# Layer two of a two-layer MLP: the first product as seven block products, weights brought in per step

## The edit

Layer two is done in three parts of 768 tokens, and in each over 8 steps of two blocks of 128 hidden units. In a step, h is a 2 x 2 block matrix (two blocks of hidden units by two halves of 384 tokens), the product of a 2 x 2 block matrix of weights (A, each block 128 units by 256 of the width) and one of x (B, each 256 of the width by 384 tokens). It is computed as seven products in place of eight: P1 = A11 B11, P2 = A12 B21, P3 = S4 B22, P4 = A22 T4, P5 = S1 T1, P6 = S2 T2, P7 = S3 T3. The S are sums of weight blocks, made by GpSimd for each step; the T are sums of x blocks, made by VectorE once for 768 tokens. Two PSUM banks, A (P1, P6, P7, P4) and B (P5, P3, then P2), take the products; ScalarE copies the intermediate values to SBUF and VectorE adds them. The weights of each step come from HBM while others are computed, and are split by ScalarE and VectorE in each step (so three times in all), in place of once for the whole layer. The second product takes g as the stationary operand as before, now into six banks of 128 tokens.

Tiles per step: W_raw is 128 x (8 x 2 x 128), O_raw 128 x (2 x 512), a half of h 128 x 384.

```diff
+            def sums(n):
+                unit = lambda name: W_raw[n % 2][:, W_UNIT[name]]
+                pool.wait_ge(W_in[n % 2], 48 * (n // 2 + 1))
+                nc.gpsimd.tensor_tensor(unit("S1"), unit("A21"), unit("A22"), ALU.add).then_inc(S_done, 1)
+                nc.gpsimd.tensor_tensor(unit("S3"), unit("A11"), unit("A21"), ALU.subtract).then_inc(S_done, 1)
...
+            def W_high(n, part):
+                units = slice(1, 4) if part == 0 else slice(4, 8)
...
+                nc.scalar.activation(W_hi[n % 2][:, units.start - 1:units.stop - 1], W_raw[n % 2][:, units],
+                                     ACT.Copy).then_inc(W_hi_done, 1)
...
+            for n in range(NSTEP):
+                st, j = n // NJ, n % NJ
+                leave = n > 0 and j == 0
+                take_p(n, "P1")
+                take_p(n, "P5")
+                take_p(n, "P6")
+                if leave:
+                    take_z(st - 1, 3)
+                if n + 1 < NSTEP:
+                    W_high(n + 1, 0)
+                mish(n, "C12")
+                G_high(n, "C12")
+                take_p(n, "P7")
+                if leave:
+                    take_z(st - 1, 5)
+                if n + 1 < NSTEP:
+                    W_high(n + 1, 1)
+                mish(n, "C22")
+                O_high(n)
+                G_high(n, "C22")
+                if n == 0:
+                    take_y(TILES - 1)
+                mish(n, "C21")
+                mish(n, "C11")
+                G_high(n, "C21")
+                G_high(n, "C11")
...
+            def W_lower(n):
+                dve.wait_ge(W_hi_done, 2 * n + 2)
+                nc.vector.tensor_tensor(W_lo[n % 2][:, 1:8], W_raw[n % 2][:, 1:8], W_hi[n % 2][:].bitcast(F32),
+                                        ALU.subtract).then_inc(W_ready, 1)
...
+            for n in range(NSTEP):
...
+                sum12(n)
+                if leave:
+                    take_z(st - 1, 4)
+                G_lower(n, "C12")
+                sum22(n)
...
+                sum11(n)
+                G_lower(n, "C22")
+                if leave:
+                    take_z(st - 1, 0)
+                O_lower(n)
+                G_lower(n, "C21")
+                G_lower(n, "C11")
+                if leave:
+                    take_z(st - 1, 2)
+                if n + 1 < NSTEP:
+                    W_lower(n + 1)
+                if st + 1 < NS:
+                    for name in X_T_AT.get(j, ()):
+                        X_sum(st + 1, name)
+                    for name in X_LO_AT.get(j, ()):
+                        X_lower(st + 1, name)
...
+            def product(n, name):
+                st, j = n // NJ, n % NJ
+                a, b = PRODUCT[name]
+                if name == "P1":
+                    pe.wait_ge(W_ready, n + 1)
+                    if n:
+                        pe.wait_ge(bank_a_taken, 4 * n)
+                elif name == "P6":
+                    pe.wait_ge(bank_a_taken, 4 * n + 1)
+                elif name == "P7":
+                    pe.wait_ge(bank_a_taken, 4 * n + 2)
+                elif name == "P4":
+                    pe.wait_ge(bank_a_taken, 4 * n + 3)
+                elif name == "P5" and n:
+                    pe.wait_ge(c11_done, n)
+                elif name == "P3":
+                    pe.wait_ge(p5_taken, n + 1)
+                elif name == "P2":
+                    pe.wait_ge(c12_done, n + 1)
...
+                for i in range(2):
+                    for m, (w, x) in enumerate(((w_hi_part, hi), (w_hi_part, lo), (w_lo_part, hi))):
+                        last = nc.tensor.matmul(BANK_A if on_a else BANK_B, w[:, i, :], x[:, i, :],
...
+            def down(n, i):
...
+                if i == 3:
+                    pe.wait_ge(O_ready, n + 1)
+                    pe.wait_ge(G_ready, 4 * n + 2)
+                elif i == 0:
+                    pe.wait_ge(G_ready, 4 * n + 4)
...
+                for f in range(2):
+                    for m, (a, w) in enumerate(((0, O_hi), (0, O_lo), (1, O_hi))):
+                        last = nc.tensor.matmul(Z[i], G[n % 2][:, f, a, cols], w[n % 3][:, f, :],
...
+            for n in range(1, NSTEP):
+                product(n, "P1")
+                down(n - 1, 3)
+                product(n, "P5")
+                product(n, "P6")
+                down(n - 1, 4)
+                product(n, "P3")
+                down(n - 1, 5)
+                product(n, "P7")
+                down(n - 1, 0)
+                product(n, "P2")
+                product(n, "P4")
+                down(n - 1, 1)
+                down(n - 1, 2)
```

More of the change, by code:

```diff
@@ L14 @@
 XPASS = 3
-LAG_A, LAG_B = 3, 4
-HA, HB = 2, 4
+LAG_A = 3
+HA = 2
+HALF_T = 384
 WARM_UP = 2
@@ L95, in linear_attention_moe_kernel @@
         kinv, _ = place("kinv", [P, NP, 1])
+        chunk = lambda u: weights + u * DM * 4
+        both = lambda name, shape, at: (place(name + "_raw", shape, F32, at)[0], place(name, shape, F32R, at)[0])
+        x_at = ((chunk(0), chunk(16)), (chunk(53), g_at))
+        w_at = ((xhi_at[1], shared), (chunk(11), chunk(26)))
+        o_at = (chunk(22), chunk(33), chunk(49))
+        X_hi = [place(f"X{i}_hi", [P, 7, 2, HALF_T], F32R, x_at[i][0])[0] for i in range(2)]
+        T_raw, T_lo = zip(*[both(f"T{i}", [P, 4, 2, HALF_T], x_at[i][1]) for i in range(2)])
+        W_hi = [place(f"W{i}_hi", [P, 7, 2, P], F32R, w_at[i][0])[0] for i in range(2)]
+        W_raw, W_lo = zip(*[both(f"W{i}", [P, 8, 2, P], w_at[i][1]) for i in range(2)])
+        O_hi = [place(f"O{i}_hi", [P, 2, DM], F32R, o_at[i])[0] for i in range(3)]
+        O_raw, O_lo = zip(*[both(f"O{i}", [P, 2, DM], o_at[i] + 2 * DM * 4) for i in range(3)])
+        G = [place(f"G{i}", [P, 2, 2, SUPER], F32R, chunk(37 + 6 * i))[0] for i in range(2)]
+        hbuf, _ = place("hbuf", [P, 2, SUPER], F32, chunk(30))
+        cbuf, _ = place("cbuf", [P, 4, HALF_T], F32, xhi_at[0])
         s_col, _ = place("s_col", [P, 1])
@@ L131, in xlo_tile, with x_half, x_raw, x_low @@
             return xlo[:, i, TILE * T:TILE * T + w]
-        def last_rows(i):
-            return xy[:, 2 * i:2 * i + 2, FULL * TILE:N]
+        X_UNIT = {name: i for i, name in enumerate(("B11", "T1", "T2", "B22", "T3", "B21", "T4"))}
+        T_UNIT = {name: i for i, name in enumerate(("T1", "T2", "T3", "T4"))}
+        B_PART = {"B11": (0, 0), "B12": (0, 1), "B21": (1, 0), "B22": (1, 1)}
+        W_UNIT = {name: i for i, name in enumerate(("A21", "A11", "A12", "A22", "S1", "S2", "S3", "S4"))}
+        PRODUCT = {"P1": ("A11", "B11"), "P2": ("A12", "B21"), "P3": ("S4", "B22"), "P4": ("A22", "T4"),
+                   "P5": ("S1", "T1"), "P6": ("S2", "T2"), "P7": ("S3", "T3")}
+        def x_half(tensor, st, name):
+            rows, half = B_PART[name]
+            at = SUPER * st + HALF_T * half
+            return tensor[:, 2 * rows:2 * rows + 2, at:at + HALF_T]
+        def x_raw(st, name):
+            return T_raw[st % 2][:, T_UNIT[name]] if name in T_UNIT else x_half(xy, st, name)
+        def x_low(st, name):
+            return T_lo[st % 2][:, T_UNIT[name]] if name in T_UNIT else x_half(xlo, st, name)
+        def x_high(st, name):
+            return X_hi[st % 2][:, X_UNIT[name]]
+        def staged(st, i):
+            at = SUPER * st + 2 * P * (i // 2)
+            return xy[:, 2 * (i % 2):2 * (i % 2) + 2, at:at + 2 * P]
+        def out_rows(st, i):
+            src, j = divmod(CH * st + i, TILE // P)
+            w = LAST if src == FULL else TILE
+            return out[TILE * src:TILE * src + w, :].rearrange("(r j) m -> j r m", j=w // P)[j]
+        H_PART = {"C11": (0, 0), "C12": (0, 1), "C21": (1, 0), "C22": (1, 1)}
+        ORDER = (3, 4, 5, 0, 1, 2)
+        ACT_BANKS, DVE_BANKS = (3, 5, 1), (4, 0, 2)
+        def h_half(name):
+            f, half = H_PART[name]
+            return hbuf[:, f, HALF_T * half:HALF_T * (half + 1)]
+        def g_half(n, name, part):
+            f, half = H_PART[name]
+            return G[n % 2][:, f, part, HALF_T * half:HALF_T * (half + 1)]
+        def w_in_cols(a, f):
+            return a[:, f // GF, :, f % GF * P:(f % GF + 1) * P]
         class Unit:
@@ L291, in load_v, with load_win @@
                     sp.dma_start(n.v[:, h, :, 0:D], v_u[n.u, :, h]).then_inc(v_in, 16)
[L293 to L302, removed]
-                    sp.wait_ge(y_ready, KC * TILES)
-                rows = wout_rows(layer, i)
-                sp.dma_start(wout_raw[:, rows, :], w_out_d[layer][:, rows, :]).then_inc(wout_in[i], 16)
+            def load_win(i):
+                sp.dma_start(win_part(win_raw, i), w_in_d[0][:, :, win_cols(i)]).then_inc(
+                    win_first if i == 'first' else win_in[i], 16)
@@ new lines, in load_wout, with load_W @@
+            def load_wout(i):
+                rows = wout_rows(i)
+                sp.dma_start(wout_raw[:, rows, :], w_out_d[0][:, rows, :]).then_inc(
+                    wout_first if i == 'first' else wout_in[i], 16)
```

(144 more changed lines are left out.)

332 lines of the change are left out of this document (185 added, 147 removed).

## The program it belongs to

```python
n_tokens, d_model, d_ff = (2304, 512, 2048)

def _moe_ref(x, w_in, w_out, s, b):          # layer one
    h = x @ w_in
    r = np.maximum(h, 0.0)
    g = s * (r * r) + b
    return (g @ w_out).astype(np.float32)

def _moe2_ref(x, w_in, w_out):               # layer two
    h = x @ w_in
    sp = np.where(h > 20.0, h, np.log1p(np.exp(np.minimum(h, 20.0))))
    g = h * np.tanh(sp)                      # Mish
    return (g @ w_out).astype(np.float32)
```

## Baseline

| | |
|---|---|
| time, median of 3 runs | 849.15 us (849.07 to 849.89) |
| the profiled execution's own time | 849.01 us |
| its span | 847.2 us |
| TensorE (PE) busy | 838.6 us, 99% |
| TensorE weight loads (PEld) busy | 700.4 us, 83% |
| VectorE (DVE) busy | 325.0 us, 38% |
| ScalarE (ACT) busy | 287.2 us, 34% |
| GpSimd (POOL) busy | 22.2 us, 3% |
| granted TensorE clock | 1.0 |
| chain that ended last, by engine | PE 97%, DVE 1%, DMA 1% |
| the same by line | up, L867, 47%; down_a, L885, 24%; down_b, L904, 23% |

### Its profile

The page is one execution under the profiler, slowest core; times in us unless marked ns, Lnnn a source line. Parts: engine busy times, 40 slices in busy tenths (PEclk is TensorE's granted clock), DMA queues, the critical chain, the costliest instruction groups (busy, mean ns, idle before and its releaser), DMA issues.

```text
span 847.2 us, 10137 instructions
## 1 busy us (share of the span) xinstructions
PE 838.6 (99%) x4318; PEld 700.4 (83%) x4318; DVE 325.0 (38%) x512; ACT 287.2 (34%) x463; POOL 22.2 (3%) x31
## 2 busy tenths in 40 slices
PE   7999999999999999999999999999999999999998
PEld 5788888888888889988888888898888888888886
DVE  6887656554445446433454311121111111111111
ACT  6655333332332334333444322232222232222221
POOL 5100000000000000000000000000000000000000
PEclk9999999999999999999999999999999999999999
DMA  9922201121111000012221000100000010001001
GB/s 261 337 55 66 44 22 23 38 46 30 35 35 35 14 13 13 13 51 100 100 100 50 1 1 1 51 1 0 26 1 1 0 50 1 0 1 50 1 0 50
DMA packets 58572, 36.30 MB, mean 43 GB/s; under 512 B 44704, under 2 KB 48800, under 8 KB 58528
## 3 DMA queue, kind: packets, MB, share of 16 engines
q1 hardware_dynamic: 57568, 34.55, 14.2%
q10 hardware_dynamic: 960, 1.11, 0.5%
HBM read 30.93 MB, written 4.72 MB: 42 GB/s over the span
## 4 chain that ended last, share of the span: by engine, by line
PE 97%; DVE 1%; DMA 1%; POOL 0%; SPq 0%; issue 0%; DVEq 0%
PE banks L867 47%; PE banks L885 24%; PE banks L904 23%; PE banks L848 2%; PE banks L822 1%; PE banks L835 1%; DMA q_raw<-in_q_dram 1%; DVE qmax L626 0%; DVE qsum L644 0%; POOL xy L382 0%; DVE kneg L582 0%; DVE ksum L594 0%; SPq L267 0%; DVE xy L586 0%; DVE xy L698 0%
## 5 line engine op out<-in xcount | busy, mean ns | idle before, releaser
L867 PE MATMUL banks<-xhi,win_hi 128*128 128x512 f32 (+1 forms) x640 | 240.5, 376 | 0.0
L867 PE MATMUL banks<-xhi,win_lo 128*128 128x512 f32 (+1 forms) x640 | 235.7, 368 | 0.0
L867 PE MATMUL banks<-xlo,win_hi 128*128 128x512 f32 (+1 forms) x640 | 235.6, 368 | 0.0
L904 PE MATMUL banks<-wout_hi,g 128*128 128x512 f32 x576 | 190.0, 389 | 0.0
L885 PE MATMUL banks<-g,wout_hi 128*128 128x512 f32 (+1 forms) x640 | 183.2, 371 | 0.0
L776 DVE TENSOR_TENSOR g<-g_raw,g 128x512 fp32r<-128x512 f32 (+1 forms) x80 | 51.1, 639 | 302.1 <-ACT g L558 302.1
L867 PEld LDWEIGHTS banks<-xhi,win_hi 128*128 128x128 f32 x640 | 120.7, 189 | 22.4 <-issue 1.0
L867 PEld LDWEIGHTS banks<-xlo,win_hi 128*128 128x128 f32 x640 | 120.7, 189 | 22.0 <-issue 1.0
L867 PEld LDWEIGHTS banks<-xhi,win_lo 128*128 128x128 f32 x640 | 120.6, 188 | 20.2
L554 ACT ACTIVATE g_raw<-banks 128x512 f32<-128x512 f32 (+1 forms) x80 | 44.3, 554 | 262.1 <-PE banks L904 257.0
L885 PEld LDWEIGHTS banks<-g,wout_hi 128*128 128x128 f32 x640 | 115.1, 189 | 20.0
(11 more groups left out here) (74 smaller groups left out, 382.4 us busy)
## 6 DMA issues: line engine op xcount, KB each, us to landing
win_raw<-in_moe_w_in_dram SPq DMA_DIRECT2D x7, 1024.0 KB, 7.0
wout_raw<-in_moe_w_out_dram SPq DMA_DIRECT2D x7, 1024.0 KB, 6.3
out_dram<-xy SPq DMA_DIRECT2D x18, 256.0 KB, 2.6
kbuf<-in_k_dram SPq DMA_DIRECT2D x24, 144.0 KB, 3.2
g_flat<-in_v_dram SPq DMA_DIRECT2D x24, 144.0 KB, 3.3
g_flat<-in_v_dram SPq DMA_DIRECT2D x4, 288.0 KB, 9.8
win_raw<-in_moe_w_in_dram SPq DMA_DIRECT2D x2, 512.0 KB, 12.0
wout_raw<-in_moe_w_out_dram SPq DMA_DIRECT2D x2, 512.0 KB, 8.6
```

Of the source, the lines that this page charges most:

```text
L867: last = nc.tensor.matmul(Hb[c % ring][:, 0:w], a[:, i, cols], m, start=(i == 0 and n == 0), stop=(i == KC - 1 and n == XPASS - 1))
L904: last = nc.tensor.matmul(Y[i][:, :], g[:, slot(c), a, rows], m[:, f, :], start=(f == 0 and n == 0), stop=(f == FC - 1 and n == XPASS - 1))
```

## Expected

The prediction took TensorE to bound the kernel where the change acts: 849 us, less 22 us of TensorE work, plus 62 us of stalls waiting for the weight subtraction, gives 889 us, range 873 to 904.

## On the chip

The edit cost 4.3% of the run time.

| | before | after |
|---|---|---|
| time, median (lowest to highest) | 849.52 us (849.07 to 850.14) | 886.4 us (885.52 to 887.37) |
| ratio to before, 95% interval | | 1.0434 (1.0416 to 1.0452) |
| span of the profiled execution | 847.2 us | 885.5 us |
| PE busy | 838.6 us, 99% | 834.2 us, 94% |
| DVE, ACT, POOL busy | 325.0, 287.2, 22.2 us | 449.5, 382.5, 113.4 us |

The account below looks back on a forecast made before the run.

Parts of the forecast that it names:

- TensorE has 22 us less to do: Layer two's first product goes from about 196 us of matmuls to about 174 us; the second product keeps its 864.
- The weight subtraction stalls every step by 2.7 us: Before P1 in each of 23 steps, TensorE waits for VectorE's late weight subtraction: 2.7 us each, 62 us in all.
- the sum of 5.4 us from the end of P4 to P1: ScalarE's backlog, Mish and copies, then VectorE's last subtractions and 0.1 us of hand-overs: 5.4 us, against 2.7 us of cover.
- 23 alike steps, and up to 2 us more for those that empty the output banks: Layer two: 2.7 us stall in each of 23 steps; two bank-emptying steps pay up to 2 us more, some hidden.
- Loads and GpSimd's sums have room: In layer two's steps, loads and GpSimd's sums have over half a step of room.
- The strongest way to the other side: Weight subtraction ends under the matmuls, nothing stalls, the 22 us stand: 827 us; faster by over 0.2% had chance 0.07.

## Looking back

### Why the prediction was right

It said 889 us (873 to 904), slower with a chance of 0.91; the change made the kernel 4.3% slower, 886.4 us against 849.5.

The main cause: in each step of layer two, TensorE's first product P1 waits until VectorE has split all the weights of that step, and VectorE does this 2.02 us subtraction last, behind all its work for the step before. TensorE is idle 44.3 us in 23 such waits. With this one instruction moved forward, behind the second of VectorE's sums, nothing else changed, the kernel took 833.25 us: 53 us less, and 1.9% less than the kernel before.

Step by step:

- TensorE has 22 us less to do: the direction was right, the size was 6 us too large. With the waits gone the gain is 849.2 - 833.3 = 16 us. (By the prediction's own spacings the first product before is 197 us and not 196, which would have made the forecast gain 23.) The seven products were sized rightly; an eighth added to the kernel without waits cost 23.8 us. The prediction took 0.227 us for each of the second product's 864 matmuls, measured where all matmuls had 512 columns; between 384-column ones they take 0.2305 us, 3 us in all: the first nine behind a change of width are 231 ns apart, later ones 227. It happens in the old kernel as well when only the width of its first product is cut to 384 columns. A further 2 us are 384-column matmuls at 0.175 us on average and not 0.173, and 1.2 us are idle time in two waits near the start of layer two.
- The weight subtraction stalls every step by 2.7 us: the mechanism was right, in all 23 steps; a regular one loses 1.93 us (1.82 us of distance between matmuls and 0.11 us of a slower start). The step that was off is the sum of 5.4 us from the end of P4 to P1; it measured 4.59 us. (P4 is the last of a step's seven products; C22, C21 and C11 are blocks of h, and O the second product's weights.) It put ScalarE's two Mish, its two copies and its backlog in front of VectorE's work, one behind another. In fact the backlog was done when P4 ended, and the rest runs beside VectorE's work: VectorE is busy from the moment P4 ends, with the subtractions for C22, for O and for C21, and ScalarE's copies are ready when it comes to them. What counted was VectorE's own queue, 4.56 us of it without a pause. When the weights were split one place earlier, 0.46 us of the queue sooner, every regular wait became 0.46 us shorter and the kernel took 873.3 us.
- 23 alike steps, and up to 2 us more for those that empty the output banks: their waits were 1.7 us longer than the others, 3.35 against 1.66 us. Not foreseen were the first step, with no matmuls of the second product to cover anything (4.4 us), and the clock: from within the first gap on, and behind those two, the granted clock of TensorE stood at 1.2 GHz for 6.8, 3.4 and 3.4 us; the two steps with 3.4 us of it took 19.1 us in place of 17.55. These made up for part of what the regular steps cost less than thought: the stalls were sized at 62 us and came to 53, all these included.
- Loads and GpSimd's sums have room: right. With all loads and sums behind the second step left out, the kernel without waits stayed at 0.981 of the time before (833.9 us against 833.3).
- The strongest way to the other side, that the subtraction ends under the matmuls, did not happen in the kernel as changed. It is what happens when the subtraction is moved: three places up, 836.6 us; to where its input is first ready, 833.3 us.

The total came nearer than its terms: the gain 6 us too large and the stall 9 us too large have opposite signs. That the point lay only 2.6 us from the result is in that part luck; the mechanism and the sign are not.

That TensorE had room in those gaps, and was not slowed all over, shows in a kernel with six more 512-column matmuls per step in front of the wait: over 31 us of work, and the time went from 886.4 to 887.6 us.

### What to carry to other kernels

A product that needs data of the next step waits for the last thing that its producer does before them: read the producing engine's order from the last instruction that releases TensorE backwards, add the durations up to the matmuls that cover them, and move or divide that instruction before judging the algorithm. Here one line's place was worth 53 us, over three times the 16 us by which the change without the waits beats the old kernel; splitting the instruction so that the first product waits for a seventh of it brought 42 us. When sizing a chain over two engines, add up each engine's own queue and take the longer, and take a matmul's cost from a stretch with the same mixture of widths.

### What the runs showed of the hardware

Matmuls of fp32r operands, each with its own weights, were 120 ns (256 columns), 173 ns (384) and 226.6 ns (512) apart in runs of one width: by these figures 13 ns and 0.416 ns per column. Where 384- or 256-column ones stand between them, 512-column ones are 230.4 to 231.5 ns apart. The Trainium skill, "TensorE: Matmul & The Clock Gate", section "Back-to-back issue gap", gives columns at 2.4 GHz and about 2.5 ns for a single matmul; the slope agrees with these rows, the fixed part here is 11 ns larger. The extra 4 ns of mixed widths lie in the first nine 512-column matmuls behind the narrower ones; those from the tenth on are 227 ns apart. Why was not tried.

The length of a gap alone does not say whether the clock drops. In the kernel as changed the 20 idle gaps of TensorE of 1.66 us were never followed by 1.2 GHz. One of 2.01 us was, in the kernel with the weight subtraction three places up. Of 2.15 us, with VectorE's two bank copies put behind the weight subtraction, both were. Of 3.35 us, in the kernel as changed, both were. Of 2.28 us, with that subtraction one place up, and of 2.71 us, with six more matmuls in front of the wait, one was and one was not. One of 2.80 us, with the subtraction in two parts, was not. The gap of 4.40 us in the first step was followed by 6.8 us at 1.2 GHz in the kernel as changed, and by 3.4 us in two others. What decides is left open.

VectorE and GpSimd slow each other down when both read two tensors in SBUF. In the kernel as changed the timeline has them side by side from 517.7 us; L839 makes the low parts of x's blocks and of their sums, L498, L500 and L502 are the sums of weight blocks, and all read two SBUF tensors:

```profile
517.70 1.49 DVE L839 TENSOR_TENSOR xlo<-xy,X_hi 128x768 fp32r<-128x768 f32 x1
519.12 1.49 DVE L839 TENSOR_TENSOR T<-T_raw,X_hi 128x768 fp32r<-128x768 f32 x1
```

```profile
518.34 1.45 POOL L498 TENSOR_TENSOR W_raw<-W_raw 128x256 f32<-128x256 f32 x1
519.75 1.45 POOL L500 TENSOR_TENSOR W_raw<-W_raw 128x256 f32<-128x256 f32 x1
521.28 0.74 POOL L502 TENSOR_TENSOR W_raw<-W_raw 128x256 f32<-128x256 f32 x1
```

With GpSimd's sums left out, in the kernel without waits, the same VectorE instruction takes 0.95 us on average, and a GpSimd sum that has no VectorE instruction beside it 0.74 us. The Trainium skill, "SBUF — State Buffer", section "SBUF: two separate sides", says that the pair of ports the two share is a lock which one of them holds for its whole instruction while the other blocks; the trace agrees, 0.54 us more on one side and 0.71 us on the other. So does the first sum of that step: it begins at 517.23, inside the weight subtraction, and takes 1.15 us, while the subtraction that began before it keeps its 2.02 us. It cost the kernel without waits nothing: without the sums and loads it took 833.9 us, with them 833.3.
